# Moving the round trip of the experts' hidden rows and the weight requests to the SP queue, and reordering SP's last loads of the attention stage

### What does this kernel compute?

```python
out_d = sm_attn(q_d, k_d, v_d); out_up = np.repeat(out_d, factor, axis=2)
mask = np.abs(pos[:, None] - pos[None, :]) < factor
out_local = np.matmul(softmax(masked scale*q@k.T), v)
x = (out_up + out_local)                      # [4*576, 512]
logits = x @ w_gate                           # [.., 8]
local_gate = sigmoid(x @ w_local)
e = argmax(logits) if s == 0 or local_gate < 0.5 else e of the row before
out[b, s] = softmax(logits)[e] * (np.maximum(x @ w1[e], 0) @ w2[e])
```

### What does the change do?

Three edits.

1. SP's order at the end of the attention: `v_win` of unit 14 comes first, then the gate weights, `v_win` of unit 15, and the first `w2` last. `first_hi` of pieces 0 to 3 waits for `w1` alone, that of pieces 4 to 7 for `w2` (a semaphore of its own, `s_first2_in`).
2. The stores and fetches of the hidden rows are issued by SP (`h_store`, `h_back` in SP's block), and ACT's stream loses them with its wait on its own relu. ACT's `w1` split is no longer interrupted by `h_back`.
3. SP's weight requests are made tile by tile and in two DMAs of 1 MB each. In its stream for tile t: stores of t; first half of `w1` of the expert after that of tile t+1, if t+1 is an expert's first tile; fetches of t; second half of `w1`; a wait for S(t-2); both halves of `w2` of the next expert, if t-1 is an expert's first tile. Four register loads per tile tell it what is due.

```diff
+        s_first2_in = sem("s_first2_in")
-            load_first_w2()
-
+
+            load_v_win(UNITS - 2, 0)
             for g in range(HP):
...
-            load_v_win(UNITS - 2, 0)
             load_v_win(UNITS - 1, 1)
+            load_first_w2()
...
-            load_w1(1)
-            load_w2(1)
+            for i in range(PIECES):
+                load_w1(1, PLACE, i)
+            for i in range(PIECES):
+                load_w2(1, PLACE, i)
+
+            def load_next(load, e, at, first, last):
+                with sp.If(e != 0):
+                    for place in (0, PLACE):
+                        with sp.If(at == place):
+                            for i in range(first, last):
+                                load(e, place, i)
+
+            def h_store(t, par):
+                for n in range(2):
+                    wait(sp, s_relu, 2 * t + n + 1)
+                    sp.dma_start(h_rows[par, :, n * 512:(n + 1) * 512],
+                                 h_act[:, n * 512:(n + 1) * 512]).then_inc(s_hw[n], 16)
+
+            def h_back(t, par):
+                wait(sp, s_ht, 2 * t)
+                for a in range(QUADS):
+                    wait(sp, s_hw[a // 2], 16 * (t + 1))
+                    sp.dma_start(h_part[32 * a:32 * a + 32, :]...,
+                                 h_rows[par]...[a]).then_inc(s_hp, 16)
+
+            def next_of(t):
+                return (sp.value_load(tab_next[0:1, one(t)], min_val=0, max_val=E - 1),
+                        sp.value_load(tab_next_w[0:1, one(t)], min_val=0, max_val=PLACE))
+
+            def tile(t, par, w1=True, w2=True):
+                h_store(t, par)
+                if w1:
+                    e, at = next_of(t + 1)
+                    load_next(load_w1, e, at, 0, 1)
+                h_back(t, par)
+                if w1:
+                    load_next(load_w1, e, at, 1, PIECES)
+                if w2:
+                    e, at = next_of(t - 1)
+                    wait(sp, s_y, t - 1)
+                    load_next(load_w2, e, at, 0, PIECES)
+
+            h_store(0, 0)
             sp.wait_ge(s_weight_t, 1)
             for s in range(2):
                 sp.dma_start(w_rows...[s], weight_t[:, 64 * s:64 * s + QS]).then_inc(s_wrow, 16)
+            h_back(0, 0)
             sp.wait_ge(s_tabs, 1)
-            for e in range(2, E):
-
-                last = sp.value_load(tab_end[0:1, e - 2:e - 1], min_val=1, max_val=MT)
-                sp.wait_ge(s_h, last)
-                load_w1(e)
-                sp.wait_ge(s_y, last)
-                load_w2(e)
+            e, at = next_of(1)
+            load_next(load_w1, e, at, 0, PIECES)
+            tile(1, 1, w2=False)
+            for t in range(2, SURE):
+                tile(t, t % 2)
+            used = sp.value_load(tab_end[0:1, E - 1:E], min_val=1, max_val=MT)
+            for t in range(SURE, MT):
+                with sp.If(used > t):
+                    tile(t, t % 2, w1=(t < MT - 1))
...
-                act.wait_ge(s_first_in, 16 * (2 * KD + 1))
+                if i < FPIECES // 2:
+                    act.wait_ge(s_first_in, 16 * 2 * KD)
+                else:
+                    act.wait_ge(s_first2_in, 16)
...
-                    wait(act, s_relu, 2 * t + n + 1)
-                    act.dma_start(h_rows[par, :, cols], h_act[:, cols]).then_inc(s_hw[n], 16)
-
-            def h_back(t, par):
-                ...
...
-                if w:
-                    split_next_hi(t, s_w1_in, s_w1_hi, 0, W1C, 0, 1)
-                h_back(t, par)
-                if w:
-                    split_next_hi(t, s_w1_in, s_w1_hi, 0, W1C, 1, 2)
-                split_next_hi(t - 2, s_w2_in, s_w2_hi, W1C, W2C, 0, 2)
+                    split_next_hi(t, s_w1_in, s_w1_hi, 0, W1C)
+                split_next_hi(t - 2, s_w2_in, s_w2_hi, W1C, W2C)
```

More of the change, by code:

```diff
@@ L395, in load_first_w2, with load_w1, load_w2 @@
                 sp.dma_start(w_ring[:, WCOLS + W1C:2 * WCOLS].bitcast(F32).rearrange("p (c d) -> p c d", c=KF),
[L396 to L408, removed]
+                             w2v[0, :, :, :]).then_inc(s_first2_in, 16)
+            def load_w1(e, at, piece):
+                n = KD // PIECES
+                sp.dma_start(w_ring[:, at + WCOLS + piece * n * F:at + WCOLS + (piece + 1) * n * F].bitcast(F32).rearrange(
+                                 "p (c f) -> p c f", c=n),
+                             w1v[one(e), :, piece * n:(piece + 1) * n, :].rearrange("o p c f -> p (o c) f")
+                             ).then_inc(s_w1_in, 16)
+            def load_w2(e, at, piece):
+                n = KF // PIECES
+                sp.dma_start(w_ring[:, at + WCOLS + W1C + piece * n * D:at + WCOLS + W1C + (piece + 1) * n * D].bitcast(F32).rearrange(
+                                 "p (c d) -> p c d", c=n),
+                             w2v[one(e), :, piece * n:(piece + 1) * n, :].rearrange("o p c d -> p (o c) d")
+                             ).then_inc(s_w2_in, 16)
             load_qk(0, 0)
@@ L815, in _, with split_hi, split_next_hi @@
                                  ACT.Exp).then_inc(s_expl, 1)
[L817 to L819 removed]
+            def split_hi(s_in, s_hi, e, at, cols):
+                act.wait_ge(s_in, e * (16 * PIECES))
                 n = cols // PIECES
[L821 removed]
+                for i in range(PIECES):
                     nc.scalar.copy(w_ring[:, bass.ds(at + i * n, n)],
                                    w_ring[:, bass.ds(at + (WCOLS + i * n), n)].bitcast(F32)).then_inc(s_hi, 1)
[L825 removed]
+            def split_next_hi(t, s_in, s_hi, at, cols):
                 e = act.value_load(tab_next[0:1, one(t)], min_val=0, max_val=E - 1)
@@ L829, in split_next_hi @@
                     split_hi(s_in, s_hi, e,
-                             act.value_load(tab_next_w[0:1, one(t)], min_val=0, max_val=PLACE) + at, cols, first, last)
+                             act.value_load(tab_next_w[0:1, one(t)], min_val=0, max_val=PLACE) + at, cols)
             def first_x_hi():
```

16 lines of the change are left out of this document (5 added, 11 removed).

### What did one profiled run look like?

One profiled execution on the slowest core, in us unless ns is written; L12 is line 12 of the kernel. 1 busy time (PEld: TensorE's weight loads), 2 busy tenths in 40 slices (PEclk: granted clock), 3 DMA queues, 4 the chain that ended last, 5 costly groups with the idle time before them and its releaser, 6 DMA issues.

```text
span 492.9 us, 12936 instructions
## 1 busy us (share of the span) xinstructions
PE 436.4 (89%) x3907; PEld 342.7 (70%) x3908; DVE 307.0 (62%) x511; ACT 230.1 (47%) x397; POOL 296.5 (60%) x321
## 2 busy tenths in 40 slices
PE   7999999995999289997999989998879788699983
PEld 3888888884678155776888777787658566578862
DVE  5788888885476788546735836662680674947540
ACT  4787777776465013334424524442550633625320
POOL 7877777786492007875853746783574553875321
PEclk9999999999899568997999999999989999989998
DMA  8989999997035684594596589569459496764430
GB/s 178 180 187 193 186 192 198 193 214 207 4 76 139 150 275 147 166 286 131 157 364 201 163 252 290 159 208 337 128 173 363 118 357 185 257 183 127 144 101 30
DMA packets 105501, 93.65 MB, mean 190 GB/s; under 512 B 49207, under 2 KB 84023, under 8 KB 105465
## 3 DMA queue, kind: packets, MB, share of 16 engines
q1 hardware_dynamic: 79864, 57.78, 44.5%
q10 hardware_dynamic: 19872, 24.13, 16.7%
q0 software_dynamic: 5728, 11.30, 7.6%
HBM read 71.66 MB, written 22.82 MB: 192 GB/s over the span
## 4 chain that ended last, share of the span: by engine, by line
PE 30%; DMA 18%; SPq 16%; issue 10%; DVE 10%; ACTq 9%; ACT 5%; DVEq 1%; POOL 0%; POOLq 0%
PE psum L1573 16%; DMA h_rows<-tile_bufs 9%; DMA h_part<-h_rows 7%; ACTq L860 4%; SPq L378 4%; SPq L372 3%; PE psum L1285 3%; SPq L351 3%; ACT w_ring L822 3%; ACTq L827 3%; SPq L355 2%; PE psum L1469 2%; DVE h_raw L1213 2%; SPq L362 2%; PE psum L1480 2%
## 5 line engine op out<-in xcount | busy, mean ns | idle before, releaser
L660 POOL DMA_INDIRECT tile_bufs<-x_rows,from_part x96 | 121.0, 1261 | 86.5 <-DVE x_raw L1201 59.3
L1573 PE MATMUL psum<-w_ring,h_t 128*128 x552 | 137.9, 407 | 20.6 <-DVE h_t L1220 12.7
L1573 PEld LDWEIGHTS psum<-w_ring,h_t 128*128 128x128 f32 x552 | 106.0, 194 | 50.6 <-issue 26.1
L1573 PE MATMUL psum<-w_ring,xg_t 128*128 x552 | 133.0, 397 | 7.0 <-DVE w_ring L1187 6.1
L1573 PEld LDWEIGHTS psum<-w_ring,xg_t 128*128 128x128 f32 x552 | 104.6, 190 | 32.4 <-issue 8.6
L1187 DVE TENSOR_TENSOR w_ring<-w_ring (+1 forms) x28 | 63.4, 2296 | 38.4 <-ACT w_ring L822 38.4
L822 ACT CAST w_ring<-w_ring (+1 forms) x28 | 52.4, 1908 | 56.4 <-issue 36.8
L1213 DVE STREAM_TRANSPOSE h_raw<-h_part 128x512 f32<-128x512 f32 x46 | 29.9, 689 | 78.3 <-DMA h_part<-h_rows 78.3
L851 ACT ACTIVATE tile_bufs<-psum 128x512 f32<-128x512 f32 x46 | 27.4, 596 | 68.8 <-issue 37.5
L868 ACT CAST h_t<-h_raw 128x512 fp32r<-128x512 f32 x46 | 27.2, 619 | 59.8 <-DVE h_raw L1213 58.7
L675 POOL DMA_INDIRECT slot_w<-w_rows,from_row x23 | 31.2, 1356 | 18.2 <-DVE tile_bufs L1228 11.7
(11 more groups left out here) (189 smaller groups left out, 621.9 us busy)
## 6 DMA issues: line engine op xcount, KB each, us to landing
w_ring<-moe_w SPq DMA_DIRECT2D x15, 2048.0 KB, 11.8
h_rows<-tile_bufs ACTq DMA_DIRECT2D x46, 256.0 KB, 3.0
h_part<-h_rows ACTq DMA_DIRECT2D x92, 128.0 KB
early<-q SPq DMA_DIRECT2D x32, 144.0 KB, 3.9
early<-k SPq DMA_DIRECT2D x32, 144.0 KB, 4.1
early<-v SPq DMA_DIRECT2D x16, 288.0 KB
x_rows<-early SPq DMA_DIRECT2D x48, 96.0 KB, 2.5
early<-v SPq DMA_DIRECT2D x32, 120.0 KB
```

The lines of the kernel that those rows point to most:

```text
L660: pool.indirect_dma_start(xg[:, t % 2, s * 128:(s + 1) * 128], None, x_parts[:, :], bass.IndirectOffsetOnAxis(from_part[:, t, s:s + 1], 0) ...
L1573: ins = mm(bank[b][:, :], rows, w_ring[:, bass.ds(at + (off + c * width + n * 512), 512)], start=(c == 0 and k == 0), stop=(c == chunks - ...
```

### What were the times without the change?

| what | value |
|---|---|
| time, median of 3 runs | 493.46 us (492.14 to 495.67) |
| the profiled execution | 494.61 us, of which 492.9 us from the first to the last instruction (the span) |
| granted TensorE clock, mean | 0.952 |
| PE busy | 436.4 us (89% of the span) |
| DVE, ACT, POOL busy | 307.0, 230.1, 296.5 us |
| moved by DMA | 93.65 MB, 190 GB/s over the span |
| one relu (L851), `h_hi` (L868), `h_lo` (L1220), `h_tr` (L1213), two of each per tile | 0.60, 0.62, 0.67, 0.69 us |
| one piece of a weight split: ACT (L822), DVE (L1187); two per matrix | 1.91, 2.30 us |
| eight issues of one `v_win` on SP, undisturbed; from the last issue of unit 14's windows to landing | 3.2 us; 3.8 us |
| ACT from its last DMA issue of a tile to its next instruction, with two register loads and branches between | 1.7 to 2.1 us |

### Faster or slower?

Run time went down by 7.1%.

The changed kernel takes **459.15 us** (median, 458.22 to 460.90) against 494.56 us (492.14 to 497.36) for the kernel before: a ratio of 0.929 with a 95% interval of 0.922 to 0.935. The prediction was 461 us with a range of 455 to 476. Medians and ranges here take in every run, the ratios leave out runs more than 1.5% above the fastest run of the same kernel.

What follows compares the result with a forecast made beforehand. PE was taken to bound the experts' stage at 5.60 us per product, with 34.4 us of waits and slow products removable at most. 494.6 - 6.5 + 2.4 - 29.2 = 461.3, stated as 461 us, range 455 to 476.

Steps and rivals of the forecast that it cites:

- two tail waits: PE's waits at the end of the experts' stage, read as its own register loads, about 2.2 us, expected to stay.
- Part 1: Last attention loads reordered: PE's value-window wait and lower clock go, -7.7 us; ACT's wait for `w2` gives back 1.2; net -6.5.
- Part 2: Experts' stage, SP carrying the hidden rows: at most 32.2 us of PE's waits go, less 3.0 residue: -29.2 us.
- above all the standing for landed stores: Experts' stage: the main item removed from ACT's stream per tile; ACT had stood 8.10 us in its own stream.
- slack of 11 us: Hidden rows' round trip: ready 11.5 us after f(t) ends, while S(t) starts 22.4 us after it.
- margin of 1.4 us: DVE in tiles with both weight splits: `h_lo` done at 21 us after f(t)'s end, against S(t) at 22.4; twice.
- Relu within 0.5 us of each f(t)'s end: Sign of being right: ACT's relu in the experts' stage starts at most 0.5 us after its product ends.
- The rule against the edit: Trainium skill: engines alternate between queues, one ring goes in order, so SP's rows wait for weights ahead; unchanged unless delay exceeds slack.
- Part 3: Start of the experts' stage: tile 0's fetches stand behind SP's wait for transposed weights, so S(0) moves by +2.4 us.
- Rival B: Experts' stage: mechanism works but DVE and ACT stay tight, `w2` at its late bound; 12.6 us more, 474 us; chance 0.14.
- Rival C: Experts' stage: weights delay transfers whoever issues them; half of 32.2 us stays, 474 us, or all but S(1)'s, 484; chance 0.13.
- Rival D: Experts' stage: SP's control work becomes a tile's period, deciding at 2.6 us per register load; 517 us at 14 per tile; chance 0.05.

Runs made afterwards that it cites:

- old_order: The changed kernel with SP's last attention loads in the old order again (edit 1 reversed): 466.04 us, ratio 0.945.
- late_whole: The changed kernel with each weight matrix in one 2 MB DMA, both requested after the wait for S(t-2), `w2` first; rows stay on SP: 482.03 us, ratio 0.981.
- two_rings: The changed kernel with weight requests from expert 2 on issued by ACT on its own queue, hidden rows alone on SP's: 470.61 us, ratio 0.955.
- late_halves: The changed kernel with requests still in halves but both late, after the wait for S(t-2), `w2` first, then `w1`: 480.51 us, ratio 0.975.
- whole_loads: The changed kernel with early requests kept but each one DMA of 2 MB, `w1` whole ahead of the tile's fetches: 470.14 us, ratio 0.951.
- half_behind: The changed kernel with tile 0's fetches moved ahead and the second half of `w2` requested behind the next tile's stores: 462.71 us, ratio 0.938.
- fetches_first: The changed kernel with tile 0's fetches moved ahead and both halves of `w1` requested behind the fetches in every tile: 468.25 us, ratio 0.950.
- rows_by_act: The changed kernel with the hidden rows' stores and fetches on ACT again; SP keeps the new load order and tile-by-tile requests in halves: 497.44 us, ratio 1.008.
- after_again: The changed kernel unchanged, run again for comparison against the kernel before: 460.92 us, ratio 0.931.

### Why was the prediction right?

**What bounds the kernel.** Right. PE at 5.60 us per product (5.57 where nothing at all stands) was the floor, the 34.4 us of waits and slow products the whole purse, and 32.7 of it came free. One reading was wrong: the two tail waits were kept at 2.2 us as register loads of PE, but the 1.19 us one is named after DVE's `tile_bufs` in the earlier trace rows, and it is absent in the profiled run of the changed kernel and back, at 1.17 us, in its second profile.

**Part 1** (-6.5: -7.7 and +1.2). In the profile the wait and its slow products gave 7.8, as worked out. The give-back was 0.8 up to f(0), and ACT's first `w2` piece did not wait at all in this run:

```profile
126.86 1.99 ACT L819 CAST w_ring<-w_ring 128x1024 fp32r<-128x1024 f32 x2
```

But one profile was taken for the rule. Undoing the edit costs 5 to 7 us, making it alone gains 0 to 3.4; the same wait was 5.67 us in the earlier trace rows and 3.13 in `old_order`; and of twelve profiles with the new order four had ACT wait 1.2 to 1.5 us for that piece and seven not at all. The twelfth, the changed kernel's second profile, of a run of 466.63 us, has the longest wait, and f(0) starts at 190.4 us in it against 186.2:

```profile
130.28 1.04 ACT L819 CAST w_ring<-w_ring 128x1024 fp32r<-128x1024 f32 x1 [3.35 <-DMA w_ring<-moe_w]
```

The prediction's working had 1.6 to 6 us, less 0.4; most profiles lie below that and none above it. So 1.2 us is a price between the cases, and 7.7 is the upper end of what the edit frees. What the edit is worth in the measured gain is not known better than by the two times above, so that -6.5 fits is partly luck. Another 1.2 us came in ahead of unit 14, which no step had. It is scatter: PE is there at 115.7 to 117.0 us in fourteen profiles, and at 117.0 and 116.0 in the two of the changed kernel.

**Part 2** (-29.2). The sum was right within 3.5 us; of the residue of 3.0 there was the 2.07 us at S(17), and the tail's 2.2 went down to some 0.6 by scatter. The cause was half right. The step that failed is "above all the standing for landed stores": with the issuer alone moved (`late_whole`) the gain is 8.7 us, not 29. So the number is right for a reason that the prediction did not have: it came out because the diff also held the early requests. What I had put aside as part of the same edit, asking earlier and in halves, is needed for the other 20, because taking ACT's stand away brings up the next in line, ACT's stand for weights. I read the earlier trace rows, `w1` asked for 9 us late, and gave it no term.

The slack of 11 us for the round trip was that of a tile without a load. SP's timeline in the tiles with both matrices, store to fetch:

```profile
351.80 0.88 SPq L489 DMA_DIRECT2D h_rows<-tile_bufs  x2
...
363.71 1.76 SPq L496 DMA_DIRECT2D h_part<-h_rows  x4
...
376.89 1.64 SPq L489 DMA_DIRECT2D h_rows<-tile_bufs  x2
...
389.06 1.75 SPq L496 DMA_DIRECT2D h_part<-h_rows  x4
```

12 us each, where the prediction had 3 for the landing plus 2.6 for `w2` ahead. (The expectation of `two_rings` calls these tiles 16 and 17; they are 15 and 17.) It still fits, since DVE is not there sooner. DVE's timeline, the split and `h_tr(17)`:

```profile
390.58 4.49 DVE L1227 TENSOR_TENSOR w_ring<-w_ring  x2 [2.32 <-ACT w_ring L877]
394.99 1.30 DVE L1253 STREAM_TRANSPOSE h_raw<-h_part 128x512 f32<-128x512 f32 x2
```

`h_tr(17)` has no wait for its rows; it stands behind the split, and the split behind the landing. The prediction's margin of 1.4 us named this place; it was overdrawn by 2.07 us, and the variants that ask for weights later or whole (`late_whole`, `late_halves`, `whole_loads`, `half_behind`, `fetches_first`) lost most there. "Relu within 0.5 us of each f(t)'s end" therefore failed in those tiles: f(16) ended at 362.09 and f(18) at 384.36, and their relus began 4.3 and 7.8 us later, behind the `w2` splits; the first:

```profile
362.76 3.72 ACT L877 CAST w_ring<-w_ring  x2 [1.86 <-DMA w_ring<-moe_w]
366.39 1.07 ACT L906 ACTIVATE tile_bufs<-psum 128x512 f32<-128x512 f32 x2
```

**The rule against the edit.** In a tile with 4 MB due the rows do wait for all of it: ACT's `w2` splits, which need both halves landed, start at 362.76 and 388.49 us, and the fetches, which need the stores landed, at 363.71 and 389.06. That agrees with the rule of the Trainium skill that the prediction cites (one ring in order). But two queues were no better in the total (`two_rings`), and in tile 7, with one matrix due, the single stream is what puts the rows first (`rows_by_act` against after). The delay stayed under the slack, as the forecast had it, but with far less than 11 us to spare in the loaded tiles.

**Part 3** (+2.4). +2.33 us, gap 2.70. Right, and worth another 1.4 to 1.7 us in profiles where S(0) is slow behind it.

**Rival B** (margins of DVE and ACT) named the right tiles, but its price, 12.6 us, was not paid. **Rival C** (half of the gain stays away because weights delay whoever issues) is not the changed kernel. `late_whole` and `late_halves` fall on its 474 to 484 (482.0 and 480.5), but not by its mechanism: their gaps at f(15) and f(17) are waits for split weights that were asked for late, and the one at S(17) stands behind the splits. **Rival D** did not come. SP's control work was dearer than its term: from the end of a store's issue at 211.64 to the first half's request at 213.72 it is 2.1 us for two register loads with their branches, about 1.0 each where 0.65 was taken, far from the 2.6 at which it would have decided.

```profile
210.81 0.83 SPq L489 DMA_DIRECT2D h_rows<-tile_bufs  x2
213.72 0.40 SPq L402 DMA_DIRECT2D w_ring<-moe_w  x1
```

### What carries over to other kernels?

Count what an engine waits for after the wait you remove: moving blocking DMA issues off a computing engine pays only if the next thing in its stream, here the weights, is there in time; test the two halves of such an edit apart, since here they gave -9 and +7 us alone and -30 to -31 together. Where small urgent transfers and large ones meet, order their requests from one stream, the small ones ahead, and try a part of the large one in the time in which a small one lands. Work slack out for the densest place, not for a steady one.

### What was not expected of the hardware?

- A 1 MB request one step later in a busy stretch cost more than its own delay: `fetches_first` asked for the first half of `w1` 5.5 and 6.0 us after the stores of tiles 14 and 16 instead of 3.3 and 3.0, and lost 12 to 13 us. That the losses of several tiles and the slow products behind the gaps add up to it is read from the trace, not isolated.
- A queue of its own gave a small transfer little protection: 6.7 to 9.7 us from store to fetch in `two_rings`, against 3.5 to 12.2 on one queue, and 0.36 MB of rows against 1.03 MB of weights in 5 us in `rows_by_act`.
- The products behind a pause of some 2.7 us are slower in some runs and not in others: S(0) took 5.85 us in the profiled run of the changed kernel and 7.2 to 7.4 in `late_whole`, `whole_loads`, `old_order`, `two_rings` and `late_halves`, with pauses of 2.3 to 2.8 us there, and 7.40 behind 2.76 us in `after_again`, which is the changed kernel itself. In the kernel before, f(15) took 7.36 us behind 3.18 and f(17) 5.71 behind 2.89. The windows of 206 to 214 us, with busy time by engine, then granted clock, DMA share and GB/s, of the changed kernel and then of `late_whole` (0.79 is a mean: in windows of 1 us it is 0.50, that is 1.2 GHz, from 207 to 209 us and 1.00 before 206 and after 210); what decides it was not found:

```profile
206.00:214.00 8.00, 7.87 (x34) 6.43 (x35) 6.57 (x6) 4.95 (x5) 6.66 (x5) 1.00 0.50 157
```

```profile
206.00:214.00 8.00, 7.62 (x26) 6.09 (x27) 6.58 (x7) 4.92 (x6) 6.78 (x5) 0.79 0.55 167
```
